# TensorE begins with two blocks of a weight product, and SyncE orders the early loads by waits

**Profiler page.** How to read it: one execution, slowest core, us unless ns; L and a number is a source line. 1 busy time by engine, 2 the same in 40 slices (tenths; PEclk the granted TensorE clock), 3 DMA queues, 4 the chain that set the end, 5 groups by cost and what they waited for, 6 DMA issues and landing times.

```text
span 886.1 us, 21505 instructions
## 1 busy us (share of the span) xinstructions
PE 863.9 (98%) x9328; PEld 690.9 (78%) x9328; DVE 419.7 (47%) x584; ACT 249.5 (28%) x443; POOL 288.4 (33%) x284
## 2 busy tenths in 40 slices
PE   4899999999999999999999999999999999999998
PEld 3566788787888787788787788878888888888886
DVE  3354686647655765567656445532222222223121
ACT  2243333332223222322232133222222322222212
POOL 5343556555546554556455233310000000000000
PEclk9999999999999999999999999999999999999999
DMA  9686344223313230323020015020101102020000
GB/s 308 196 264 233 91 122 132 81 91 91 101 40 96 85 114 28 115 63 115 27 94 22 2 58 176 20 72 1 37 37 34 38 1 72 0 72 1 36 1 36
DMA packets 26509, 70.93 MB, mean 80 GB/s; under 512 B 3968, under 2 KB 7744, under 8 KB 25184
## 3 DMA queue, kind: packets, MB, share of 16 engines
q1 hardware_dynamic: 26416, 69.56, 25.0%
HBM read 57.36 MB, written 11.01 MB: 77 GB/s over the span
## 4 chain that ended last, share of the span: by engine, by line
PE 94%; DVE 2%; issue 1%; DMA 1%; ACT 1%; SPq 0%; ACTq 0%; DVEq 0%
PE bank L264 14%; PE bank L265 14%; PE bank L266 14%; PE more_score_banks L264 9%; PE more_score_banks L265 7%; PE more_score_banks L266 7%; PE bank L640 5%; PE score_banks L532 4%; PE bank L551 4%; PE score_banks L264 4%; PE score_banks L265 4%; PE score_banks L266 4%; PE bank L599 1%; PE score_banks L580 1%; PE score_banks L563 1%
## 5 line engine op out<-in xcount | busy, mean ns | idle before, releaser
L952 POOL TENSOR_TENSOR g_lo<-g,g_hi 128x512 fp32r<-128x512 f32 x96 | 125.2, 1305 | 104.3 <-ACT g_hi L1047 104.3
L1047 ACT CAST g_hi<-g 128x512 fp32r<-128x512 f32 x96 | 59.7, 622 | 348.4 <-DVE g L852 346.0
L850 DVE TENSOR_SCALAR g<-bank,alpha_sb 128x512 f32<-128x512 f32 x96 | 72.0, 750 | 178.6 <-PE bank L266 177.4
L889 DVE TENSOR_TENSOR ab<-a_sb,bank 128x512 f32<-128x512 f32 x48 | 33.0, 687 | 186.3 <-PE bank L266 126.3
L264 PE MATMUL bank<-x_hi,w_in_hi 128*128 128x512 f32 x288 | 113.1, 393 | 1.9 <-DVE g L852 1.2
L265 PE MATMUL bank<-x_lo,w_in_hi 128*128 128x512 f32 x288 | 112.2, 390 | 0.0
L266 PE MATMUL bank<-x_hi,w_in_lo 128*128 128x512 f32 x288 | 112.0, 389 | 0.0
L908 POOL TENSOR_TENSOR k_decayed<-k_decayed,products 112x512 f32<-112x512 f32 x60 | 72.1, 1201 | 111.6 <-PE score_banks L532 107.5
L264 PE MATMUL more_score_banks<-g_hi,w_out_hi 128*128 128x512 f32 x192 | 82.5, 430 | 0.0
L265 PE MATMUL more_score_banks<-g_lo,w_out_hi 128*128 128x512 f32 x192 | 75.5, 393 | 0.0
L266 PE MATMUL more_score_banks<-g_hi,w_out_lo 128*128 128x512 f32 x192 | 75.1, 391 | 0.0
(11 more groups left out here) (99 smaller groups left out, 1575.0 us busy)
## 6 DMA issues: line engine op xcount, KB each, us to landing
k_and_decay<-k_and_decay_columns SPq DMA_DIRECT2D x11, 896.0 KB, 6.0
v_sets_sb<-v_sets SPq DMA_DIRECT2D x12, 768.0 KB, 5.0
q<-q_columns SPq DMA_DIRECT2D x12, 448.0 KB, 4.3
v_sets_sb<-v_sets SPq DMA_DIRECT2D x12, 384.0 KB, 3.8
v_rows_sb<-v_rows SPq DMA_DIRECT2D x12, 384.0 KB, 5.0
first_mlp_out<-x_out SPq DMA_DIRECT2D x18, 256.0 KB, 2.3
x_lo<-first_mlp_out SPq DMA_DIRECT2D x6, 768.0 KB, 4.8
out<-out_sb SPq DMA_DIRECT2D x18, 256.0 KB, 2.2
```

The costliest lines, as they stand in the source:

```text
L850: dve.tensor_scalar(t, h_bank[:, :], 0.0, alpha_sb[:, f:f + 1], ALU.min, ALU.mult).then_inc(s_neg, 1)
L952: pool.tensor_tensor(g_lo[n % RING][:, :], g[n % 2][:, :], g_hi[n % RING][:, :].bitcast(F32), ALU.subtract).then_inc(s_glo, 1)
L1047: act.copy(g_hi[n % RING][:, :], g[n % 2][:, :]).then_inc(s_ghi, 1)
```

**Starting point.**

| | before |
|---|---|
| time, median of 3 | 887.29 us (885.88 to 887.68) |
| profiled execution: time / span | 887.95 us / 886.1 us |
| TensorE busy | 863.9 us (98%) |
| VectorE / ScalarE / GpSimd busy | 419.7 / 249.5 / 288.4 us |
| chain that ended last, TensorE's share | 94% |
| first matmul / first matmul of the first MLP | 7.52 us / 86.75 us |

**Computes.**

```python
state = alpha[:, :, t, :, None] * state + np.einsum('bhd,bhe->bhde', k[:, :, t], v[:, :, t])
y[:, :, t] = np.einsum('bhd,bhde->bhe', q[:, :, t], state)
...
h = x @ w_in                                            # (3072, 384) @ (384, 2048)
x = (np.maximum(h, 0) + alpha * np.minimum(h, 0)) @ w_out
...
h = (x @ w1) * (x @ w2) @ w3                            # w3 is 1024 x 1024
return h @ w_out                                        # moe2_w_out is 1024 x 384
```

**Patch.** TensorE works blocks 0 and 1 of the w3 product (16 of 64 products) before the first visit, and two (in the last two of the early visits three) products after each visit, where before the first three visits had none, the fourth two and the rest four. Loads for these blocks are issued first and in smaller pieces, with semaphores of their own. SyncE now waits for earlier loads to land before it issues some later ones. The product has four staging buffers for its blocks, where it had two. Chunks 0 and 1 of w_out are split at visits 15 and 16, and the later chunks at other places between the blocks of the first MLP.

```diff
-W3_AT = [0, 0, 0, 2] + [4] * 13
+W3_FIRST = 2 * F2
+W3_AT = [2] * 15 + [3, 3]
+W_OUT_AT = {15: 0, 16: 1}
+WP_RING = 4
...
+            def load_w_out2(n):
+                at = slice(2 * DM * n, 2 * DM * (n + 1))
+                sp.dma_start(w2_flat[:, at], w_out2[:, at]).then_inc(s_w2[n], 16)
+
+            sp.dma_start(w3_flat[:, 0:F2 * P // 2], w3t[0, :, 0:F2 * P // 2]).then_inc(s_w3_first, 16)
+            load_w_out2(0)
+            load_w_out2(1)
+            sp.dma_start(w3_flat[:, F2 * P // 2:], w3t[0, :, F2 * P // 2:]).then_inc(s_w3[0], 16)
+            load_w_out2(2)
+            load_w_out2(3)
+            load_w3(1)
             sp.dma_start(kb_sb[0:ROWS, 0, :], kb[0, :, 0:WIDTH]).then_inc(s_k0, 16)
             load_q(0)
+
+            sp.wait_ge(s_w3[1], 16)
             sp.dma_start(kb_sb[0:ROWS, 1, :], kb[0, :, WIDTH:2 * WIDTH]).then_inc(s_kb, 16)
             sp.dma_start(masks_sb[:, :, :].rearrange("p a b -> p (a b)"), masks).then_inc(s_masks, 16)
+            sp.wait_ge(s_k0, 16)
             load_v_low(0)
-            w2_flat = w_out2_sb[:, :, :].rearrange("p a b -> p (a b)")
-            sp.dma_start(w2_flat[:, 0:F2 // 2 * DM], w_out2[:, 0:F2 // 2 * DM]).then_inc(s_w2[0], 16)
-            load_w3(0)
-            sp.dma_start(w2_flat[:, F2 // 2 * DM:], w_out2[:, F2 // 2 * DM:]).then_inc(s_w2[1], 16)
+            sp.wait_ge(s_q[0], 16)
+            load_w3(2)
+            sp.wait_ge(s_kb, 16)
             load_v_high(0)
+            sp.wait_ge(s_vlow, 16)
...
+            sp.wait_ge(s_w3[2], 16)
             load_kb(1)
-            load_w3(2)
+            sp.wait_ge(s_vhigh, 16)
             load_q(1)
+            sp.wait_ge(s_vrow, 16)
             load_w_in(0)
+            sp.wait_ge(s_kb, 32)
             load_w_in(1)
+            sp.wait_ge(s_q[1], 16)
+            load_w3(3)
+            store_wp(0)
+            store_wp(1)
             load_v_low(1)
...
-            done = 0
+            for n in range(W3_FIRST):
+                w3_product(*divmod(n, F2))
+            done = W3_FIRST
             for s in range(EARLY):
                 attention_pe(pe, s // VISITS, s % VISITS)
...
                 if s in W_IN_AT:
                     split_w_in(W_IN_AT[s])
+                if s in W_OUT_AT:
+                    split_w_out(W_OUT_AT[s])
                 if s == VISITS + 4:
                     split_x(0)
             split_x(1)
...
-                    if i == 0 and (f == 1 or f % 2 == 0 and f != 2):
-                        split_w_out((f + 1) // 2)
+                    if i == 0 and f % 2 == 1 and 2 <= f // 2 + 1 < OUT_CHUNKS:
+                        split_w_out(f // 2 + 1)
...
-                if m >= 2:
-                    act.wait_ge(s_wps[m % 2], 16 * (m // 2))
-                act.copy(wp_stage[m % 2][:, :], wp_bank[m % 2][:, 0:DM]).then_inc(s_wpc, 1)
+                if m >= WP_RING:
+                    act.wait_ge(s_wps[m % WP_RING], 16)
+                act.copy(wp_stage[m % WP_RING][:, :], wp_bank[m % 2][:, 0:DM]).then_inc(s_wpc, 1)
```

More of the change, by code:

```diff
@@ L119, in build @@
     x2_out, x2_out_at = at("x2_out", [P, DK, TOK])
-    wp_stage = [at(f"wp_stage{r}", [P, DM], where=x2_out_at + 4 * DM * r)[0] for r in range(2)]
+    wp_stage = [at(f"wp_stage{r}", [P, DM], where=x2_out_at + 4 * DM * r)[0] for r in range(WP_RING)]
     wi_hi, wi_hi_at = at("w_in_hi", [P, DK, FF1], F32R)
@@ L185, in build @@
         s_wclo = sem("wc_lo_written")
-        s_w2 = [sem(f"w_out2_loaded{r}") for r in range(2)]
+        s_w2 = [sem(f"w_out2_loaded{r}") for r in range(F2 // 2)]
+        s_w3_first = sem("first_w3_half_loaded")
         s_w3 = [sem(f"w3_loaded{r}") for r in range(RING)]
@@ L189, in build @@
         s_wpc = sem("w3_w_out_copied")
-        s_wps = [sem(f"w3_w_out_stored{r}") for r in range(2)]
+        s_wps = [sem(f"w3_w_out_stored{r}") for r in range(WP_RING)]
         s_wpl = [sem(f"w3_w_out_loaded{m}") for m in range(F2)]
@@ L354, in store_wp @@
                 sp.wait_ge(s_wpc, m + 1)
-                sp.dma_start(wps[m], wp_stage[m % 2][:, :]).then_inc(s_wps[m % 2], 16)
+                sp.dma_start(wps[m], wp_stage[m % WP_RING][:, :]).then_inc(s_wps[m % WP_RING], 16)
             def load_wp(m):
@@ L392, in store_out @@
                   .then_inc(s_oo[i % 2], 16)
+            w2_flat = w_out2_sb[:, :, :].rearrange("p a b -> p (a b)")
+            w3_flat = w3_sb[0][:, :, :].rearrange("p k m -> p (k m)")
+            def load_w_out2(n):
[8 more added lines that the diff above has]
+            load_w3(1)
             sp.dma_start(kb_sb[0:ROWS, 0, :], kb[0, :, 0:WIDTH]).then_inc(s_k0, 16)
             load_q(0)
+            sp.wait_ge(s_w3[1], 16)
             sp.dma_start(kb_sb[0:ROWS, 1, :], kb[0, :, WIDTH:2 * WIDTH]).then_inc(s_kb, 16)
             sp.dma_start(masks_sb[:, :, :].rearrange("p a b -> p (a b)"), masks).then_inc(s_masks, 16)
+            sp.wait_ge(s_k0, 16)
             load_v_low(0)
-            w2_flat = w_out2_sb[:, :, :].rearrange("p a b -> p (a b)")
-            sp.dma_start(w2_flat[:, 0:F2 // 2 * DM], w_out2[:, 0:F2 // 2 * DM]).then_inc(s_w2[0], 16)
-            load_w3(0)
-            sp.dma_start(w2_flat[:, F2 // 2 * DM:], w_out2[:, F2 // 2 * DM:]).then_inc(s_w2[1], 16)
+            sp.wait_ge(s_q[0], 16)
+            load_w3(2)
+            sp.wait_ge(s_kb, 16)
             load_v_high(0)
+            sp.wait_ge(s_vlow, 16)
             sp.dma_start(ident[:, :], identity).then_inc(s_const, 16)
             sp.dma_start(alpha_sb[:, :], alpha).then_inc(s_const, 16)
-            load_w3(1)
             load_first(0)
             load_v_rows(0)
+            sp.wait_ge(s_w3[2], 16)
             load_kb(1)
-            load_w3(2)
+            sp.wait_ge(s_vhigh, 16)
             load_q(1)
+            sp.wait_ge(s_vrow, 16)
             load_w_in(0)
+            sp.wait_ge(s_kb, 32)
             load_w_in(1)
+            sp.wait_ge(s_q[1], 16)
+            load_w3(3)
+            store_wp(0)
+            store_wp(1)
             load_v_low(1)
-            load_w3(3)
+            load_w3(4)
+            store_wp(2)
             load_v_high(1)
-            store_wp(0)
             load_w_in(2)
@@ L420, in sp_program @@
             load_w_in(3)
-            load_w3(4)
             load_v_rows(1)
             load_w_in(4)
-            store_wp(1)
+            load_w3(5)
+            store_wp(3)
             move_last_pair(0)
@@ L427, in sp_program @@
             load_w_in(5)
-            load_w3(5)
             load_first(1)
-            store_wp(2)
             load_w_in(6)
@@ L433, in sp_program @@
             load_w_in(7)
+            store_wp(4)
             load_v_low(2)
-            store_wp(3)
             load_v_high(2)
+            load_w_out(0)
             load_w3(7)
-            store_wp(4)
-            load_w_out(0)
             load_w_out(1)
@@ L442, in sp_program @@
             load_v_rows(2)
+            store_wp(5)
             move_last_pair(1)
             load_q(3)
-            store_wp(5)
+            load_w_out(2)
+            load_w_out(3)
             store_wp(6)
             store_wp(7)
-            load_w_out(2)
-            load_w_out(3)
             for i in range(TILES - 1):
@@ L460, in sp_program @@
                 load_v_rows(u + 1)
+                if i == 0:
+                    load_w_out(5)
                 move_last_pair(u)
@@ L467, in sp_program @@
                 if i == 0:
-                    load_w_out(5)
                     load_w_out(6)
@@ L500, in sp_program @@
                 sp.wait_ge(s_oo[r], 16 * DK * (TILES // 2))
-                sp.wait_ge(s_wps[r], 16 * (F2 // 2))
+            for r in range(WP_RING):
+                sp.wait_ge(s_wps[r], 16 * (F2 // WP_RING))
             sp.wait_ge(s_x2o, 16 * DK * TILES)
@@ L631, in w3_product @@
             def w3_product(m, kk):
-                if kk == 0:
-                    if m == 0:
-                        pe.wait_ge(s_w2[0], 16)
+                if m == 0:
+                    if kk == 0:
+                        pe.wait_ge(s_w3_first, 16)
+                    if kk == F2 // 2:
+                        pe.wait_ge(s_w3[0], 16)
+                    if kk % 2 == 0:
+                        pe.wait_ge(s_w2[kk // 2], 16)
+                elif kk == 0:
                     pe.wait_ge(s_w3[m % RING], 16 * (m // RING + 1))
@@ L637, in w3_product @@
                         pe.wait_ge(s_wpc, m - 1)
-                if m == 0 and kk == F2 // 2:
-                    pe.wait_ge(s_w2[1], 16)
                 mm = pe.matmul(wp_bank[m % 2][:, 0:DM], w3_sb[m % RING][:, kk, :], w_out2_sb[:, kk, :],
@@ L1052, in copy_x2 @@
                 else:
-                    for r in range(2):
-                        act.wait_ge(s_wps[r], 16 * (F2 // 2))
+                    for r in range(WP_RING):
+                        act.wait_ge(s_wps[r], 16 * (F2 // WP_RING))
                 act.wait_ge(s_acc, F1 * (i + 1))
@@ L1066, in act_program @@
             k_right(act, 0, 0)
```

(8 more changed lines are left out.)

**Forecast.** Bound in turn by loads, the attention's chain of levels and TensorE up to the first MLP: 18 + 17 x 3.1 = 70.7, plus 8.5 gives about 79 us, 7.75 us earlier; so 879.5 us, range 873 to 886.

**Effect.** Change in run time: +0.39%.

| | before | after |
|---|---|---|
| time, median of 20 | 888.25 us (885.88 to 895.27) | 891.93 us (888.04 to 895.82) |
| ratio to before, 95% interval | | 1.0039 (1.0023 to 1.0055) |
| profiled execution: time / span | 887.95 / 886.1 us | 889.70 / 887.8 us |
| first matmul / first scores / first MLP | 7.52 / 7.52 / 86.75 us | 5.10 / 18.22 / 89.67 us |

The account below looks back on a forecast made before the run.

Parts of the forecast that it names:

- the length of a visit: Each of the 17 visits before the first MLP, with two products, takes 3.1 us, against 4.2 us with four.
- The start: Before the visits: first product at 5 us, 16 products 11.4 us plus 2 us, first scores near 18 us.
- the 16 us of idle time: TensorE's idle time in the first three windows (7.52, 5.54 and 3.09 us), into which 16 products were to go.
- The products behind the last scores: After the last scores, before the first MLP, the last 12 products, 8.5 us, hide the way of the last pair.
- The rival: Shorter visits leave weight splits waiting for staging buffers and SyncE's ordered waits: 3.7 us a visit, 890 us; slower 0.13.

**Why the prediction was wrong.**

Forecast was 879.5 us, 0.9% faster; measured was 891.93 us against 888.25 us, a ratio of 1.0039 (95% interval 1.0023 to 1.0055).

**The main cause.** The change takes products out of visits whose length they set only in small part. The last ten of the 17 visits ahead of the first MLP took 37.62 us with 36 products and 36.13 us with 19: TensorE was busy 9.8 us less and got 1.5 us for it. The rest came back as idle time, 6.6 us of waits for VectorE's steps of the attention and 1.65 us of pauses that no semaphore ended. With 26 products instead of 19 in these visits, dealt out otherwise and nothing else changed, they took 36.81 us, and the first MLP began 2.2 us earlier than in the changed kernel. Meanwhile the 16 products more ahead of these visits do cost time, 3.76 us: they add 9.8 us of busy time there and take only 6.0 us of idle time away. 3.76 - 1.49 + 0.65 us for one product more behind the visits is the 2.92 us by which the first MLP starts later in the trace (89.67 against 86.75 us). 1.2 us of it come back after that.

**The step that failed: the length of a visit.** I took 4.2 us for a visit with four products, subtracted two products, and, with 2.8 us left for TensorE and 2.7 us of VectorE work, set 3.1 us, so that 17 visits were to take 52.7 us. They took 60.9 us (18.22 to 79.11), 3.58 us each. TensorE was busy without a gap in the visits of before, and I read that as the bound, with 0.3 us to spare for everything else. It showed only that the chain through the other engines was not longer than TensorE's work; it may be nearly as long, and here it was. Where a new unit begins, ScalarE and VectorE took 6.44 us before and 6.18 us after from the copy of the transposed k to the third step of the state. TensorE's work beside it was 6.87 us before and 4.37 us after, and so it waited 1.86 us there, and 1.85 us at the next unit. An average of busy time per visit (2.7 us of VectorE) cannot show this, since the work stands in series: scores, q, mask, three steps of the state, next product. The two visits that open a unit got longer with fewer products: 4.64 us (42.98 to 47.62) where the same visit took 4.00 us (39.22 to 43.22), and 4.63 for 4.00. Other visits did get shorter, two of them by 1.30 us, which is about what the forecast took for all.

The Trainium skill, "Perfetto Trace Analysis", section "Identifying the Most-Contended Engine", takes the engine with the highest occupancy as the one to work on first, and says that TensorE's matmul busy share is no good measure of how near it is to its limit. The second half agrees with this case as far as it goes: the ten visits showed matmuls 100% of the time, but weight loads 24.80 us of 37.62 us. That 9.8 us less matmul time shortened them by only 1.5 us has another reason here, the waits for the chain through the other engines.

**The start was right, what it fills was not.** First product at 5 us (5.10 measured), first scores near 18 us (18.22), some products at half pace: 16 took 13.19 us, forecast 13.4 us. But of the 16 us of idle time that the products were to fill, 3.09 us (20 to 40 us) were two pauses inside groups of matmuls, 0.55 and 2.54 us, which filler does not remove: a pause of 2.25 us stands in the same stretch after.

**The products behind the last scores were right.** I counted 12 products and 8.5 us; in the trace 15 stand there, with 10.56 us to the first MLP, because the three of the last visit run on into them. Without those three (0.66 us each) it is 8.6 us. By that count the 17 visits took 62.9 us where the forecast had 52.7 us.

**The rival had nearly the right time for a reason that the runs do not bear out.** I named 890 us for visits of 3.7 us (by the count above they took just that) in which the weight splits wait for their staging buffers and SyncE's ordered waits. In the trace only one split waits for its load, ScalarE's at 63.75 us, for 0.46 us. Without SyncE's ten early waits the ratio was 1.0027 (1.0016 to 1.0038), and with the splits cut to a twelfth of their columns 1.0075 (1.0054 to 1.0095), with a pause of 3.58 us in the visits.

**The other parts of the change show no loss.** Four staging buffers and the other order of splits alone gave 1.0010 (0.9992 to 1.0028), with the first MLP at 86.90 us.

**What stays open.** Which link of the chain could be shortened was not isolated. With the splits of w_in narrowed, the two of VectorE that stand in it still took 0.98 and 0.93 us (1.12 and 1.07 with full columns), and the chain 5.80 us. A second set of bank slots for the product that waits for the state, and a split placed behind q on VectorE, were not tried. The run with the products between the visits cut to a twelfth of their columns (ten visits in 39.25 us) settles nothing: its granted clock was 0.65 there, and TensorE's busy time rose to 32.41 us. With one block first instead of two the time was no better (1.0045, 1.0029 to 1.0062), since the first seven visits then waited for loads and in a pause of 3.63 us; how much of the first stretch is loads, pauses and clock was not taken apart.

The profiled execution lost 1.7 us in its span, the medians 3.7 us, so that about half of the loss has no place in the traces. The mean granted clock of the timed runs was lower after (median 0.9955 of 20 runs) than in 33 runs of the kernel before, taken later beside the experiments (0.998). By an estimate from these two figures that is 2 x 0.0025 x 888 = 4.4 us more at half speed, and so a loss of at most 2.2 us. It has the size of the rest, but no run tested it, and those 33 runs were themselves faster (medians 886.49 and 887.54 us) than the 888.25 us beside the change.

**What to carry to other kernels.**

An engine that is busy without a gap is not the bound if another chain of the same stretch is nearly as long: before moving its work away, follow that chain through one round of the loop (here from the last visit of a unit into the second of the next) and price the stretch by the longer of the two. Filler work between the steps of a serial chain can be cheap where it stands: seven products put back there, 4.0 us of busy time, cost 0.68 us here, or 2.3 us if one leaves out the pauses that fell away with them. Moving it into an idle start only pays if the start's own loads and steps are not pushed back by more than that.

**What the runs showed of the hardware.**

TensorE paused inside groups of matmuls where no semaphore ended the wait, and the first of these pauses fell on the same place in its instruction stream in all eight kernels: behind the 218th matmul (the 219th in the run with one block first), counted in the timelines, whatever that matmul was. In the kernel before it was 0.55 us, in the changed one 2.25 us, with the products dealt out otherwise 3.25 us, and with one block first 3.63 us. The DMA engines' busy share in the stretch around it was 0.82 to 1.02 in all eight. The timeline of the run with the products dealt out otherwise; its matmuls up to the end of the first row are 32 + 32 + 2 + 32 + 2 + 32 + 2 + 32 + 52 = 218:

```profile
25.12 0.95 PE L577 MATMUL bank<-scores,v_sets_sb 64*48 64x64 f32 x52
29.33 0.66 PE L577 MATMUL bank<-scores,v_sets_sb 64*48 64x64 f32 x12 [3.25 <-issue]
29.92 1.65 PE L669 MATMUL bank<-w_out_sb,w_sb 128*128 128x384 f32 x2
```

Later pauses have their places too: behind the 345th matmul in the kernel before (2.54 us), and behind the 848th in four kernels (0.67 to 2.16 us: the changed one, and those without SyncE's waits, with narrow splits and with one block first, which deals its products out otherwise and pauses there ahead of a group). In the run with narrow splits two more stand behind the 1100th and the 1225th. The distances, 127, 630, 252 and 125, are near whole multiples of 126 matmuls, each with its own weight load. Not every such place has a pause: none stands behind the 848th in the run with the products dealt out otherwise.

The Trainium skill, "Runtime: NRT & Kernel Launch", section "Instruction fetch mechanics", says that an engine's instructions are brought in by DMA in blocks of 256, at a cost that is mostly hidden. A fixed place, and 126 matmuls with 126 weight loads from one to the next, fit such a refill; that it is one was not tested. The pause itself was not hidden here.

Such a pause can also cost afterwards: behind the 2.25 us of the changed kernel four product instructions took 2.43 us instead of 1.56 us. The mean granted clock between 30 and 40 us was 0.83, so a third of that stretch ran at the lower of TensorE's two levels, 1.2 GHz. And less work did not mean more speed: in the one run with the products between the visits narrowed, TensorE's granted clock over the last ten visits was 0.65, where it was 1.00 with full products.
